# Half of chunk 1's scores ahead of the first tile, and chunk 0's transfers by two queues

**Trace summary.** The page is one execution under the profiler, slowest core; times in us unless marked ns, Lnnn a source line. Parts: engine busy times, 40 slices in busy tenths (PEclk is TensorE's granted clock), DMA queues, the critical chain, the costliest instruction groups (busy, mean ns, idle before and its releaser), DMA issues.

```text
span 433.1 us, 7404 instructions
## 1 busy us (share of the span) xinstructions
PE 427.3 (99%) x2943; PEld 377.2 (87%) x2943; DVE 198.1 (46%) x353; ACT 172.5 (40%) x353; POOL 105.9 (24%) x87
## 2 busy tenths in 40 slices
PE   8899999999999999999999999999999999999997
PEld 6799999999888888888888888999999999999996
DVE  5643857666275446425222226333343333433333
ACT  5668474643552632224222225333333333333332
POOL 1897923140140120069444420000000000000000
PEclk9999999999999999999999999999999999999999
DMA  7989236262070220060222210000010000010001
GB/s 238 395 292 376 82 90 227 72 258 71 0 257 2 70 64 3 0 234 2 67 68 67 67 35 0 2 0 2 1 63 0 2 0 2 22 40 0 2 1 61
DMA packets 11236, 34.97 MB, mean 81 GB/s; under 512 B 1354, under 2 KB 3338, under 8 KB 9922
## 3 DMA queue, kind: packets, MB, share of 16 engines
q1 hardware_dynamic: 11058, 34.34, 22.9%
q10 hardware_dynamic: 144, 0.16, 0.1%
HBM read 32.41 MB, written 2.05 MB: 80 GB/s over the span
## 4 chain that ended last, share of the span: by engine, by line
PE 94%; DVE 2%; DMA 1%; ACT 1%; issue 1%; SPq 1%; DVEq 0%
PE banks L1065 50%; PE banks L1103 19%; PE banks L1089 15%; PE banks L930 3%; PE banks L967 2%; DMA qk_buf<-qk 1%; DVE o_gate L729 1%; PE banks L976 1%; PE banks L956 1%; PE banks L986 1%; PE banks L942 1%; ACT y_transposed L572 0%; DVE x L751 0%; SPq L361 0%; ACT hidden_high L640 0%
## 5 line engine op out<-in xcount | busy, mean ns | idle before, releaser
L1065 PE MATMUL banks<-x_parts,w_slots 128*128 128x512 f32 (+1 forms) x984 | 196.1, 350 | 0.1
L1065 PEld LDWEIGHTS banks<-x_parts,w_slots 128*128 128x128 f32 x984 | 158.7, 189 | 22.8 <-issue 0.4
L633 ACT ACTIVATE a_copy<-banks 128x512 f32<-128x512 f32 (+1 forms) x96 | 52.1, 543 | 132.6 <-PE banks L1065 132.4
L640 ACT ACTIVATE hidden_high<-banks 128x512 fp32r<-128x512 f32 (+1 forms) x96 | 52.2, 544 | 101.1 <-DVE banks L845 61.2
L854 DVE TENSOR_TENSOR hidden_low<-banks,hidden_high 128x512 fp32r<-128x512 f32 (+1 forms) x96 | 60.0, 625 | 61.2 <-ACT hidden_high L640 58.9
L845 DVE TENSOR_TENSOR banks<-banks,a_copy 128x256 f32<-128x256 f32 (+1 forms) x48 | 27.1, 564 | 85.7 <-PE banks L1065 78.4
L847 DVE SCALAR_TENSOR_TENSOR banks<-banks,a_copy 128x512 f32<-128x512 f32 x48 | 33.6, 700 | 69.8 <-ACT a_copy L633 69.8
L1089 PE MATMUL banks<-hidden_high,w_slots 128*128 128x256 f32 (+1 forms) x240 | 64.7, 343 | 0.0
L1103 PE MATMUL banks<-w_slots,hidden_high 128*128 128x320 f32 x216 | 47.8, 308 | 0.0
L1089 PE MATMUL banks<-hidden_low,w_slots 128*128 128x256 f32 (+1 forms) x144 | 47.4, 336 | 0.0
L1089 PEld LDWEIGHTS banks<-hidden_high,w_slots 128*128 128x128 f32 x240 | 41.3, 190 | 5.2 <-issue 0.6
(11 more groups left out here) (109 smaller groups left out, 337.3 us busy)
## 6 DMA issues: line engine op xcount, KB each, us to landing
w_raw<-w SPq DMA_DIRECT2D x12, 576.0 KB, 7.6
qk_buf<-qk SPq DMA_DIRECT2D x5, 1024.0 KB, 9.6
weights<-a_scratch SPq DMA_DIRECT2D x5, 1024.0 KB, 7.7
w_raw<-w SPq DMA_DIRECT2D x9, 352.0 KB, 2.8
w_raw_extra<-w SPq DMA_DIRECT2D x7, 352.0 KB, 5.2
tok_buf<-tok SPq DMA_DIRECT2D x6, 336.0 KB, 3.2
o_gate<-og SPq DMA_DIRECT2D x6, 320.0 KB, 2.8
tok_buf<-tok SPq DMA_DIRECT2D x6, 320.0 KB, 5.0
```

What stands on the lines that cost most here:

```text
L633: act.activation(acp[:, 0:t.size], banks[:, t.bank if t.layer else 0, 0:t.size], ACT.Identity).then_inc(copy_done, 1)
L640: act.activation(hh[:, t.n % 3, 0:t.size], banks[:, t.bank, 0:t.size], ACT.Identity).then_inc(high_done, 1)
L1065: ins = nc.tensor.matmul(banks[:, bank, 0:t.size], w, xs[:, xi, t.cols], start=(n == 0), stop=(n == len(terms) - 1))
```

**Old kernel.**

- time, median of 3 runs: 436.33 us (435.52 to 436.48)
- time of the profiled execution: 434.9 us
- its span: 433.1 us
- TensorE matmul busy: 427.3 us (99%)
- VectorE busy: 198.1 us (46%)
- ScalarE busy: 172.5 us (40%)
- GpSimd busy: 105.9 us (24%)
- chain of waits: PE 94%, DVE 2%, DMA 1%, ACT 1%, issue 1%, SP's queue 1%
- granted TensorE clock: 9 tenths or more in all 40 slices

**Reference program.**

```python
for t in range(S):
    m_new = np.maximum(f_gate[:, :, t] + m, i_gate[:, :, t])
    f_stab = np.exp(f_gate[:, :, t] + m - m_new)
    i_stab = np.exp(i_gate[:, :, t] - m_new)
    m = m_new
    C = f_stab * C + i_stab * einsum('bhd,bhe->bhde', vt, kt)
    n = f_stab * n + i_stab * kt
    y[:, :, t] = o * einsum('bhde,bhe->bhd', C, qt) / max(abs(n . qt), 1)   # o: sigmoid(o_gate)
x = (x @ w_a) * (x @ w_b) @ w_out         # 320 -> 1536 -> 320
h = x @ w_in                              # 320 -> 2048 -> 320
out = np.maximum(0.01 * h, h) @ w_out2
```

**Modification.** For chunk 0, q and k are loaded by batch and half of the heads on two queues (SyncE takes batch 0, ScalarE batch 1, with o and v), and the wait for o goes; the first weights wait for the first half of q and k. The layout of q and k is now k or q, head, step, so a half is in two pieces of 2 KB for each row. Chunk 1's first half is loaded early, and its scores stand between the two transposes of x0 in the prologue, in place of three dummy matmuls. The banks of x0's transposes and of the gates change so that banks 5 and 6 are free. On VectorE, chunk 1's two products of the first half stand at places 13 and 14 (both at 13 before), and the first state goes with the second.

```diff
-        GATES = 5
+        GATES = 7
...
-            return (4, 7) if c == 0 and b else (5, 6)
+            return ((1, 2), (4, 3))[b] if c == 0 else (5, 6)
...
             sp.dma_start(gates0[:], gates0_d).then_inc(gates0_in, 16)
-            sp.dma_start(ogate[:], o_d[:, 0]).then_inc(o_in, 16)
             sp.dma_start(gates_row[0:BH], gates_row_d).then_inc(gates_in, 16)
-            load_qk_rows(0, 0, qk0_in[0])
-            load_qk_rows(0, 1, qk0_in[1])
-            sp.wait_ge(o_in, 16)
-            load_v(0)
+            for j in range(2):
+                load_qk_half(sp, 0, 0, j, qk0_in[j])
+            sp.wait_ge(qk0_in[0], 16 * B)
             load_w1(0)
             load_w1(1)
+            for b in range(B):
+                load_qk_half(sp, 1, b, 0, qk1_in)
             load_w1(2)
...
-            load_qk(1)
+            sp.dma_start(qk[:, 1, :, HU:H], qk_d[1, :, :, HU:H]).then_inc(qk_in[1], 16)
+            sp.dma_start(qk[D:HALF, 1, :, 0:HU], qk_d[1, D:HALF, :, 0:HU]).then_inc(qk1_zeros_in, 16)
...
+            act.wait_ge(consts, 2)
+            act.dma_start(ogate[:], o_d[:, 0]).then_inc(o_in, 16)
+            for j in range(2):
+                load_qk_half(act, 0, 1, j, qk0_in[j])
+            load_v(act, 0)
             act.wait_ge(o_in, 16)
...
                 if due:                          # VectorE
                     c, n = due
-                    if n == 0 or n == 2:
+                    if c == 1 and n < 2:
+                        probs(c, 0, n)
+                        if n == 1:
+                            next_state(c - 1)
+                    elif n == 0 or n == 2:
...
                 if c == 0:                       # TensorE, scores(c, j)
                     pe.wait_ge(qk0_in[j], 16 * B)
+                elif c == 1:
+                    pe.wait_ge(qk_in[1] if j else qk1_in, 16 if j else 16 * B)
+                    pe.wait_ge(p_ready, 4 * c + 2 if j else 3)
...
             transpose_x0(0, (0,))
-            keep_warm(3, ident, ident, 0)
+            scores(1, 0)
             transpose_x0(0, (1,))
...
-                    if n == 0 or n == 2:
-                        scores(c, n // 2)
-                        if n == 0:
-                            update(c - 1)
+                    if n == 0:
+                        if c > 1:
+                            scores(c, 0)
+                        update(c - 1)
+                    elif n == 2:
+                        scores(c, 1)
```

More of the change, by code:

```diff
@@ L165, in build @@
         tok = sb(att, "tok_buf", [P, TOKW])
-        qk = sb(att, "qk_buf", [P, 2, 2, 2, HU, L])
+        qk = sb(att, "qk_buf", [P, 2, 2, H, L])
         wexp = sb(att, "weights", [P, 2, BH, L])
@@ L196, in build @@
         qk0_in = [sem(f"qk0_in{p}") for p in range(2)]
+        qk1_in = sem("qk1_in")
+        qk1_zeros_in = sem("qk1_zeros_in")
         v_in = sem("v_in")
@@ L349, in x0_parts, with load_qk_half, load_v @@
             return 2 * c + 2 if c else 0
+        def load_qk_half(engine, c, b, j, signal):
+            heads = slice(HU * j, HU * (j + 1))
+            engine.dma_start(qk[half(b), c % 2, :, heads], qk_d[c, half(b), :, heads]).then_inc(signal, 16)
+        def load_v(engine, c):
+            engine.dma_start(tok[:, BH * D:TOKW], tok_d[c, :, BH * D:TOKW]).then_inc(v_in, 16)
         block = ctx.enter_context(nc.Block())
@@ L356, in load_qk @@
                 sp.dma_start(qk[:, c % 2], qk_d[c]).then_inc(qk_in[c % 2], 16)
-            def load_qk_rows(c, j, signal):
-                for b in range(B):
-                    sp.dma_start(qk[half(b), c % 2, j], qk_d[c, half(b), j]).then_inc(signal, 16)
             def load_w1(j):
@@ L388, in load_e @@
                                  e_scratch[c - 1:c, H * b:H * (b + 1)].to_broadcast([rows, H, L])).then_inc(eab_in, 16)
-            def load_v(c):
-                sp.dma_start(tok[:, BH * D:TOKW], tok_d[c, :, BH * D:TOKW]).then_inc(v_in, 16)
             def load_k(c):
@@ L398, in load_tok @@
                 sp.wait_ge(up_ready, c)
-                load_v(c)
+                load_v(sp, c)
                 load_k(c)
@@ L492, in q_decayed @@
                 pool.wait_ge(qk_in[c % 2], 16 * ((c + 1) // 2))
+                if c == 1:
+                    pool.wait_ge(qk1_in, 16 * B)
+                    pool.wait_ge(qk1_zeros_in, 16)
                 pool.wait_ge(eab_in, 32 * c)
-                halves = qdec[0:TWO].rearrange("p (j x) t -> p j x t", x=HU)
-                nc.gpsimd.tensor_tensor(halves, qk[0:TWO, c % 2, :, 1], halves, ALU.mult).then_inc(qdec_ready, 1)
+                nc.gpsimd.tensor_tensor(qdec[0:TWO], qk[0:TWO, c % 2, 1], qdec[0:TWO], ALU.mult).then_inc(qdec_ready, 1)
             def state_decayed(c):
@@ L927, in scores @@
                     for b in range(B):
-                        rows = half(b, HALF if c else D)
-                        ins = nc.tensor.matmul(banks[:, s_bank(c, j, b), x * L:(x + 1) * L], qk[rows, c % 2, j, 0, x],
-                                               qk[rows, c % 2, j, 1, x], start=True, stop=True)
+                        h = HU * j + x
+                        rows = half(b, D if c == 0 or (c == 1 and j == 0) else HALF)
+                        ins = nc.tensor.matmul(banks[:, s_bank(c, j, b), x * L:(x + 1) * L], qk[rows, c % 2, 0, h],
+                                               qk[rows, c % 2, 1, h], start=True, stop=True)
                 ins.then_inc(s_ready, 1)
@@ L1030, in turn_gates @@
             def turn_gates():
+                pe.wait_ge(pre, 7)
                 pe.wait_ge(pre0, 7)
                 nc.tensor.transpose(banks[:, GB, 0:BH], wst0[0:BH], ident[0:BH, 0:BH])
-                pe.wait_ge(pre, 7)
                 for k, src in enumerate((w_row, wst)):
@@ L1153 @@
     qk = np.stack([x.reshape(B, H, NCH, L, D).transpose(2, 0, 4, 1, 3) for x in (k, q)], axis=3)
-    qk = np.pad(qk, ((0, 0), (0, 0), (0, HALF - D), (0, 0), (0, 0), (0, 0))).reshape(NCH, P, 2, 2, HU, L)
-    qk = qk.transpose(0, 1, 3, 2, 4, 5)
+    qk = np.pad(qk, ((0, 0), (0, 0), (0, HALF - D), (0, 0), (0, 0), (0, 0))).reshape(NCH, P, 2, H, L)
     v1 = np.concatenate([v, np.ones((B, H, S, 1), v.dtype), np.zeros((B, H, S, 1), v.dtype)], axis=3)
```

**Outcome.** New time over old: 1.0092, so slower.

| | before | after |
|---|---|---|
| time, median | 435.92 us (4 runs, 435.17 to 436.48) | 439.88 us (4 runs, 439.15 to 440.31) |
| span of the profiled execution | 433.1 us | 438.5 us |
| TensorE matmul busy | 427.3 us (99%) | 427.6 us (98%) |
| mean granted clock | 1.0 | 0.996 |

The changed kernel is slower: ratio 1.0092, 95% interval 1.0071 to 1.0114, or 3.96 us between the medians. The two profiled executions lie 5.4 us apart, because before's is at the fast end of its runs and after's at the slow end of its own (440.31 us). What follows is read from these two traces, so its terms add up to 5.4 us and not to 3.96. Before's median was 436.33 us when the change was predicted; a fourth run made it 435.92.

What follows compares the result with a forecast made beforehand. TensorE's nearly gapless stream bounds the kernel; the new wait for the score banks delays it 2.35 us, with the gains of 1.09 + 0.2 us already inside: 436.33 + 2.35 = 438.7 us, range 436.9 to 441.5.

Steps and rivals of the forecast that it cites:

- 2 us more if the clock fell: TensorE, idle ahead of chunk 1's second score half: if its clock falls during that time, 2 us on top of 438.7 us.
- the main wait: Chunk 1's second score half waits for VectorE's later product, behind tile 7's hidden_low; TensorE idles over 3 us.
- the time at which the score banks come free: VectorE frees banks 5 and 6 at 44.0 us, or 43.85 with the earlier first tile; scores start near 43.9.
- ScalarE's queue: Busy from 33.71 us through the exponentials of 38.97; the change shortens it only by a first tile some 0.2 us earlier.
- The forecast of 2.35 us: Chunk 1's second score half starts near 43.9 instead of 41.55 us, moved half and prologue's gain included; nothing behind recovers it.
- The moved scores fit: Prologue: half of chunk 1's scores just about fits the gap ending when x0's second transpose starts at 16.49.
- their gain: Moving half of chunk 1's scores into the prologue's gap takes 1.09 us out of TensorE's stream.
- Chunk 0's transfers were worth little: Prologue: earlier q and k of chunk 0 gain about 0.2 us, TensorE's wait for the last, which lands at 9.08.

**Why the prediction was right, and where its terms were off.**

The prediction was 438.7 us, or 2.35 us slower than the 436.33 us it started from, and 2 us more if the clock fell; measured were 439.88 us, 3.96 us slower than 435.92. The direction and the main wait were right; the time at which the score banks come free was put too early, and the clock was left out of the sum, both to the same side.

**The main cause was named, and the runs show it.** VectorE's second product of chunk 1's first score half went one place later, behind tile 7's `hidden_low`. That subtraction waits for ScalarE (0.89 us before it), which works almost without a pause from slot 8's weights on. The product reads one of banks 5 and 6, into which the second half of the scores is written, so TensorE idled 3.20 us in front of that half. With that split alone in the kernel before, TensorE idled 3.35 us there and the kernel took 438.88 against 435.17 us, 3.71 us slower. With the split alone undone in the changed kernel, the wait was gone and the kernel took 436.10 against 434.86 us, 1.24 us slower instead of 3.96. With chunk 0's transfers put back on one queue in the changed kernel, it took 441.83 us with the split and 438.21 us without. So by the medians the split is worth 2.7 to 3.7 us. The 2.7 is the least sure: it comes from differences taken on two chips, and by the ratios (1.0092 and 1.0049) it is 1.9 us, as three of the ten runs without the split were over 3 us slower than the others.

**When the banks come free was mis-sized.** The prediction took nothing to make ScalarE's queue later: the weights of slot 8 (those of tile 8), which start it, 0.2 us earlier, and the second half of the scores at 43.9 us. The queue started 1.22 us later (34.93 instead of 33.71 us) and the scores at 45.41. What the prediction left out are the weight transfers: the weights of slot 3, those of tile 3, were issued at 14.96 us (11.43 before) and released ScalarE at 20.40 after a wait of 1.37 us that was not there before. That made TensorE idle 0.97 us ahead of tile 2, and the gates' arithmetic on VectorE and its transfer to `a_scratch` (issued at 23.30 us, 22.06 before) came later; slot 8's weights were issued behind it, at 27.11 us (24.62 before). This chain stands in the trace, but no run shows that the whole 1.22 us come from the new order: with the split alone, so with the transfers of before, slot 8's weights came 17.35 us behind the start of the first tile, against 16.31 in the trace of before and 17.60 in the changed kernel's.

**The clock was in the text as an "if", of 2 us, and not in the sum.** It fell: the granted clock was 0.50 behind the idle time, the score half took 1.77 instead of 1.09 us, and tile 8 took 3.01 instead of 2.11, together 1.6 us. The prediction gave no working for its 2 us; with the split alone the half clock cost 2.6 us in the profiled run. Ten dummy matmuls in the idle time brought nothing: 439.76 against 434.86 us before on that chip, although three of those four runs had a mean clock of 1.0. So that these 1.6 us can be had back is not shown. The 3.86 us by which the scores start later and these 1.6 us are the 5.4 us between the two profiled executions. The forecast of 2.35 us is 3.1 us short of that and only 1.6 us short of the 3.96 us between the medians; that it comes so near is in part luck, for no term of it says why the medians should lie closer than the two traces.

**The moved scores fit, and their gain was lost ahead of the wait.** They took 1.16 us in the gap, and x0's second transpose started at 16.42 (16.49 before). The fit is tight: in the profiled runs with dummy matmuls in the idle time, and with the first weights earlier, the same half waited 0.40 and 0.59 us for its q and k, and the transpose started at 17.14 and 17.16. In the changed kernel TensorE lost 0.97 us ahead of tile 2 and 0.60 us ahead of tile 7, where ScalarE's copy of tile 6 came too late: 1.57 us for 1.09 us gained.

**Chunk 0's transfers were worth little, as said, but for another reason.** The prediction gave them 0.2 us, the time that TensorE had waited for the last piece. The first half of chunk 0's scores started at 7.77 us instead of 7.89, the second at 9.05 instead of 9.12, and the first tile at 17.33 instead of 17.40: 0.07 us. The second queue pays for the layout: with all four pieces on SyncE's queue their issue took 3.45 us (1.48 in the old layout), and the second half started at 10.74 us. The Trainium skill says in "DMA: Bandwidth & Descriptors", section "Issuing engines are not separate DMA queues", that issuing on several engines saves only the time of the issue; the trace agrees that issue time is saved, with two transfers in 1.85 us on SyncE beside two in 2.20 us on ScalarE, against four in 3.45 us on one.

What stays open: what delays slot 3's weights, and how much of slot 8's lateness is chance. With the first weights issued at 5.39 instead of 7.53 us, TensorE still idled 1.38 us ahead of tile 2. The early 320 KB of chunk 1 ahead of those weights and the pieces of 2 KB were not taken apart.

**What to carry to other kernels.**

Before moving a step on an engine that is mostly idle (VectorE at 46% here), look at what reads or writes the same bank next, and at what stands ahead of the step's new place in the queue: one place later put it behind a busy ScalarE and stopped TensorE for 3.2 us. Price an idle time of TensorE with the clock behind it, in these traces 1.6 us on top of 3.2 and 2.6 us on top of 3.35. A move into a gap gains only if the stream it leaves does not run into the next engine's queue: here 1.09 us of matmuls left the stream and 1.57 us of waits for ScalarE's copies came in.

**What the runs showed of the hardware that was not expected.**

- Issuing a q and k transfer of the same 160 KB took 0.86 us of SyncE's queue in pieces of 2 KB and 0.37 us in pieces of 4 KB (3.45 and 1.48 us for four).
- The granted clock fell behind an idle time of 1.84 us in the profiled run with dummy matmuls: it was 1.00 in the idle time (40 to 41 us), 0.57 from 43 to 44 us, after TensorE had started again at 41.81, and 0.50 from 44 to 45 us.
- The same transfers vary much between executions: slot 8's weights released ScalarE at 34.93 us in the changed kernel and at 37.63 us in the one with dummies, whose code differs only behind that point. Of these 2.7 us, 1.94 are a later issue (29.05 instead of 27.11 us).
